# Half-height last token tile: matmuls and transposes over 64 rows in place of 128 zero-padded rows

### Which function is being tuned?

```python
# B, H, S, D = 8, 8, 576, 64;  C = H * D = 512
q_s = softmax(q, over the head dimension);  k_s = softmax(k, over the sequence)
kv  = einsum('bhsd,bhse->bhde', k_s, v)
x   = einsum('bhsd,bhde->bhse', q_s, kv)      # then laid out as (B, S, C)
# token and channel mixer: w_tok1 (576, 256), w_tok2 (256, 576), w_ch1 (512, 1536), w_ch2 (1536, 512)
u   = x + (relu(x^T @ w_tok1) @ w_tok2)^T
y   = u + relu(u @ w_ch1) @ w_ch2
# second channel mixer: w_ch1 (512, 2048), w_ch2 (2048, 512)
out = y + relu(layer_norm(y) * g @ w_ch1') @ w_ch2'
```

### What was edited?

Every operand of TensorE that belongs to the last token tile is cut to the rows that hold data. The kv matmul and the product with the low part of `w_tok1` contract over 64 rows in place of 128. The transposes read 64 rows of q against a 64 by 64 identity and write 64 columns per channel block in place of 128. The product of the stacked high and low parts stays at 128 rows. The four memsets that made the padding, and the semaphore wait ahead of them, are gone.

```diff
-    CONSTS = 10
+    CONSTS = 6
...
-            tail = slice(ST[-1][1], P)
-            pool.wait_ge(consts_made, 5)
-            nc.gpsimd.memset(qt[tail, NT - 1, :], 0.0).then_inc(consts_made, 1)
-            nc.gpsimd.memset(t1_lo[tail, NT - 1, :].bitcast(fp32), 0.0).then_inc(consts_made, 1)
-            nc.gpsimd.memset(ke[tail, NT - 1, :], 0.0).then_inc(consts_made, 1)
-            nc.gpsimd.memset(vt[tail, NT - 1, :, 0:P], 0.0).then_inc(consts_made, 1)
...
-                        x = mm(dst, ke[:, t, c * P:(c + 1) * P], vt[:, t, c, :],
+                        x = mm(dst, ke[0:rows, t, c * P:(c + 1) * P], vt[0:rows, t, c, :],
                                start=t == 0, stop=t == NT - 1)
...
-                        x = nc.tensor.transpose(bank_qT(b, t)[:, c * P:(c + 1) * P], qt[:, t, c * P:(c + 1) * P],
-                                                ident[:, :])
+                        x = nc.tensor.transpose(bank_qT(b, t)[:, c * P:c * P + rows],
+                                                qt[0:rows, t, c * P:(c + 1) * P], ident[0:rows, 0:rows])
...
-                mm(dst, q_hi[:, t, cols], t1_lo[:, t, :], start=False, stop=False)
-                return mm(dst, q_hi[:, t, cols], t1_hi[:, t, :], start=False, stop=True)
+                mm(dst, q_hi[0:rows, t, cols], t1_lo[0:rows, t, :], start=False, stop=False)
+                return mm(dst, q_hi[0:2 * rows, t, cols], t1_hi[0:2 * rows, t, :], start=False, stop=True)
```

### What does the profiler show before the change?

One profiled execution on the slowest core, in us unless ns is written; L12 is line 12 of the kernel. 1 busy time (PEld: TensorE's weight loads), 2 busy tenths in 40 slices (PEclk: granted clock), 3 DMA queues, 4 the chain that ended last, 5 costly groups with the idle time before them and its releaser, 6 DMA issues.

```text
span 1618.8 us, 20144 instructions
## 1 busy us (share of the span) xinstructions
PE 1590.1 (98%) x7748; PEld 1348.8 (83%) x7748; DVE 601.1 (37%) x940; ACT 356.8 (22%) x643; POOL 244.4 (15%) x215
## 2 busy tenths in 40 slices
PE   6999999999999999999989999999999999999999
PEld 5999998888888888888868888888888888888887
DVE  7989831221211212213363324243333333332411
ACT  5665631111111111111211111111111211111110
POOL 6677666000000000002820000000000000000000
PEclk9999999999999999999989999999999999999999
DMA  8887752210202202012220202001020202020100
GB/s 250 252 261 250 232 187 79 78 48 31 78 0 78 78 0 78 23 54 99 96 91 1 78 1 78 0 18 60 0 78 0 78 0 78 0 78 0 52 0 27
DMA packets 72883, 120.17 MB, mean 74 GB/s; under 512 B 4944, under 2 KB 23952, under 8 KB 72848
## 3 DMA queue, kind: packets, MB, share of 16 engines
q1 hardware_dynamic: 68368, 105.01, 19.9%
q0 software_dynamic: 4480, 14.68, 2.8%
HBM read 91.36 MB, written 28.31 MB: 74 GB/s over the span
## 4 chain that ended last, share of the span: by engine, by line
PE 96%; DVE 2%; DMA 1%; issue 0%; ACT 0%; POOL 0%; SPq 0%; DVEq 0%; ACTq 0%
PE bank L850 30%; PE bank L852 30%; PE bank L851 30%; PE bank L874 2%; PE bank L885 1%; PE bank L965 1%; DVE x_in L809 1%; DMA ke<-k 0%; DMA qt<-q 0%; PE bank L906 0%; DVE q_sum L620 0%; PE bank L996 0%; PE bank L997 0%; PE bank L907 0%; PE bank L859 0%
## 5 line engine op out<-in xcount | busy, mean ns | idle before, releaser
L815 DVE SCALAR_TENSOR_TENSOR h_lo<-bank,h_hi 128x512 fp32r<-128x512 f32 x252 | 174.2, 691 | 953.1 <-ACT h_hi L575 953.1
L575 ACT ACTIVATE h_hi<-bank 128x512 fp32r<-128x512 f32 x252 | 151.0, 599 | 1137.2 <-PE bank L852 1137.2
L852 PE MATMUL bank<-x_hi,w_early 128*128 128x512 f32 x576 | 224.1, 389 | 0.0
L851 PE MATMUL bank<-x_lo,w_early 128*128 128x512 f32 x576 | 224.1, 389 | 0.0
L850 PE MATMUL bank<-h_hi,w_early 128*128 128x512 f32 x576 | 224.1, 389 | 0.0
L851 PE MATMUL bank<-h_lo,w_early 128*128 128x512 f32 x576 | 224.1, 389 | 0.0
L852 PE MATMUL bank<-h_hi,w_early 128*128 128x512 f32 x576 | 224.1, 389 | 0.0
L850 PE MATMUL bank<-x_hi,w_early 128*128 128x512 f32 x576 | 224.1, 389 | 0.0
L850 PE MATMUL bank<-x_hi,w_late 128*128 128x512 f32 x432 | 169.4, 392 | 7.2 <-DVE x_lo L759 7.2
L851 PE MATMUL bank<-x_lo,w_late 128*128 128x512 f32 x432 | 169.2, 392 | 0.0
L852 PE MATMUL bank<-x_hi,w_late 128*128 128x512 f32 x432 | 169.0, 391 | 0.0
(11 more groups left out here) (117 smaller groups left out, 1912.4 us busy)
## 6 DMA issues: line engine op xcount, KB each, us to landing
kt<-kT SPq DMA_DIRECT2D x32, 288.0 KB, 5.4
u_scratch<-u_out SPq DMA_DIRECT2D x32, 288.0 KB, 2.8
x_in<-u_scratch SPq DMA_DIRECT2D x9, 1024.0 KB, 6.8
res<-u_scratch SPq DMA_DIRECT2D x9, 1024.0 KB, 8.8
y_scratch<-y_out SPq DMA_DIRECT2D x9, 1024.0 KB, 5.1
x_in<-y_scratch SPq DMA_DIRECT2D x9, 1024.0 KB, 7.0
res<-y_scratch SPq DMA_DIRECT2D x9, 1024.0 KB, 8.8
qt<-q SPq DMA_DIRECT2D x32, 256.0 KB, 4.1
```

Of the source, the lines that this page charges most:

```text
L575: nc.scalar.activation(h_hi[:, j % 2, :], bank[j % 2][:, 0:GROUP], ACT.Relu)\
L815: nc.vector.scalar_tensor_tensor(out=h_lo[:, j % 2, :], in0=bank[j % 2][:, 0:GROUP], scalar=0.0, in1=h_hi[:, j % 2, :], op0=ALU.max, op1=A ...
L851: mm(dst, a_hi, b_lo, start=False, stop=False)
L852: return mm(dst, a_lo, b_hi, start=False, stop=stop)
```

### How long did it take before?

| | |
|---|---|
| median of 3 runs | 1619.51 us (1617.76 to 1620.47) |
| the profiled execution: time, span | 1620.47 us, 1618.8 us |
| TensorE matmuls | 1590.1 us busy, 98% of the span, 7748 instructions |
| TensorE weight loads | 1348.8 us busy, 83% |
| VectorE, ScalarE, GpSimd | 37%, 22%, 15% |
| granted TensorE clock, mean | 0.997 |
| share of the chain that ended last | PE 96%, DVE 2%, DMA 1% |

### What was expected?

The prediction took TensorE to set the time in stage A. From 1619.5 us it added 10.2 us for 128 changes of row height and subtracted 1.7 us for narrower transposes, giving 1628.0 us, range 1616 to 1637 us.

### Faster or slower?

Run time went up by 1.3%.

The kernel became slower: 1640.33 us (median of 4 runs, 1639.33 to 1641.49) against 1619.13 us before (1617.76 to 1620.47). The ratio is 1.0129, with a 95% interval of 1.0114 to 1.0143. That is 21.2 us more.

The account below looks back on a forecast made before the run.

Parts of the forecast that it names:

- TensorE sets the time there, so its loss reaches the end: Stage A, 100 to 140 us: matmuls busy all 40.00 us, VectorE 35.77, so TensorE's gains or losses reach the end.
- A matmul over 64 rows costs what one over 128 costs: kv and the product with w_tok1's low part: cost follows the 129 streamed columns, unchanged, so 64 rows save nothing.
- The steps were found and counted: Possible paid changes from 128 to 64 rows: 8 in a batch's kv, 8 in g; 16 new, 128 in all.
- A step costs 0.08 us: Price per change of matmul kind, read behind four transposes as 0.20 against 0.12 us; 10.2 us added in all.
- The transposes save 1.7 us: 32 tail transposes stream 64 columns for 128; at half their 0.107 us distance they save 1.7 us.
- The memsets cost nothing: Removing the memsets saves nothing: GpSimd's first work behind them waits for VectorE's maximum of q, 0.33 us later.
- The way to the other side: 64 rows are no change of kind; transposes and shorter start waits give 1616 us; chance 0.15 for faster by over 0.2%.

### Why was the prediction right in direction and wrong in size?

**The main cause.** The change puts 64-row matmuls between 128-row ones, and TensorE loses time at every step from one height to the other: the matmul behind the step starts later, and its weight load starts together with it in place of 0.12 us ahead. A step costs 0.19 us where nothing else stands in its way: the kv product has seven steps between its first and its last matmul and takes 5.98 us in place of 4.63. The change has 18 steps in each batch, and a steady batch grew from 25.43 to 28.38 us, which is 2.95 / 18 = 0.16 us a step on average. The average is lower because one pair of steps falls on a wait that was there before, and because the narrower transposes give some time back. Seven of the eight batches pay; in the first the loss is hidden by waits for loads (kv of the second batch starts at 47.56 us in place of 47.64). In the two traces the seven together lose 20.0 us, and the medians of the runs differ by 21.2 us. With the same 64-row work reordered so that 10 steps are left of 18, the kernel took 1630.17 us in place of 1640.33; with the tail cut to 96 rows in place of 64 it took 1618.80 us, as before.

**TensorE sets the time there, so its loss reaches the end.** Right. The matmuls of a steady batch are busy for the whole of it, before and after.

**A matmul over 64 rows costs what one over 128 costs.** Right. 64-row matmuls of kv that stand together start 0.11 us apart, as those of 128 rows do, so half the rows save nothing.

**The steps were found and counted.** Nearly. That a change to 64 rows might be one that TensorE pays for was the forecast's best thought. It took 16 new steps in a batch, 8 in kv, 8 in g, and dropped the two around the tail transposes because these stand between other kinds of matmul already. Those two cost as well: with the transposes alone cut to 64 rows a batch grew by 0.17 us, though by estimate their narrower output saved 0.19. It also let all eight batches pay, where the first does not: 128 steps in place of 126, so these two errors all but cancel by luck.

**A step costs 0.08 us.** This is the step that failed. The 0.08 us were taken from the change between the transposes and the float32r matmuls behind them, as 0.20 less 0.12 us, and were to stand for a change of height. But that change costs nothing. The 0.20 us distance has a short one ahead of it: from the first transpose to the first float32r matmul it is 0.36 us, where four distances of 0.107 are 0.43. From the first transpose to the second float32r matmul it is 0.56 us, and 4 x 0.107 + 0.12 is 0.55. So no row of the kernel before had a price for what the change does, and that 0.08 came within a factor of two or so of it is luck. What the runs showed in its place is the 0.19 us of one step, or 0.16 us averaged over a steady batch. With 0.16 us for 0.08, and without a saving of the transposes, which that average already holds, the forecast's sum gives 1619.5 + 128 x 0.16 = 1640 us. Its range ended at 1637 us.

**The transposes save 1.7 us.** Nearly right for the transposes, wrong for the kernel. Halving the columns was taken to halve the distance, from 0.107 to 0.053 us. It went to 0.06 us (0.08 us for 96 columns), so 32 transposes are worth some 1.5 us. But the two steps around each four of them cost more than that: with the transposes alone cut, the kernel took 1620.05 us against 1618.47, which the runs alone can't tell from no change, and each batch in its trace is 0.17 us longer.

**The memsets cost nothing.** Borne out by the trace. Without them GpSimd stands idle 2.17 us ahead of its first subtraction in place of 0.33, and that starts at 4.50 us as against 4.43, since it waits for VectorE. Taking them out alone was not tried.

**The way to the other side**, that 64 rows are no change of kind, was wrong for 64 and is what 96 rows do.

Left open: the price of a step down to 32 rows, which was not tried. The medians differ by 1.2 us more than the seven batches of the two traces, which is within the spread of the runs. And the traces show when a weight load starts at a step, but not what inside TensorE holds it back.

### What carries over to other kernels?

Keep a ragged last tile of 64 rows zero-padded above 64 (96 rows did as well as 128) when its matmuls stand between full ones on a busy TensorE: half the rows save no time, and each step of height costs up to 0.19 us. If the short matmuls are needed, put them together, as the cost is by the step and not by the matmul. When a price is read off a trace, take the whole stretch from the last undisturbed start to the next one and compare it with the same number of plain distances. One long distance can be paid back by a short one ahead of it, as behind the transposes here, and one event can lengthen three. And do not rely on "busy", which stayed at 100% while 40 fewer matmuls went through in 40 us.

### What did the hardware show beyond that?

- At a change between 128 and 64 rows the weight load starts together with its matmul, where otherwise it starts 0.12 us ahead under the matmul before it. The step then costs 0.19 us. Between 128 and 96 rows it cost nothing: the distances stayed at 0.12 us.
- A matmul that was not touched gets slower by its neighbour: the stacked 128-row one behind a 64-row one went from 281 to 386 ns on the record, and the work behind it starts 0.10 us later.
- Plain float32 transposes start 0.11 us apart with 128 columns, 0.08 us with 96 and 0.06 us with 64, in a row of their kind.
- Going from plain float32 transposes to float32r matmuls of the same height cost nothing: 0.56 us for five distances that are 0.55 us in plain rows. The start of the first float32r matmul is early (0.03 us behind the last transpose), that of the second late by as much.
- With TensorE idle for 7 us the granted clock fell to 1.2 GHz, and it was there for 10.2 us in one execution and 6.8 us in another; that alone moved the time by 1.4 us.
